# Interleaving an inverse with its transpose, and spreading weight loads and tail zeros, in a delta-rule attention and mixture-of-experts kernel

## The edit

The tiles `inv` and `F` change their layout. Before, the inverse and its transpose lay one behind the other in rows of their own; now they lie interleaved element by element, so that each is read and written at every second element, and one piece of a load brings both (256 or 128 bytes in place of 128 or 64). The raw weights of expert 0 were two DMAs of 1.5 MB behind chunk 8; now they are seven of about 0.4 to 0.5 MB, one behind each of the chunks 2 to 8. The zeros of the tail of `expert_out` were 17 DMAs of 128 rows from a tile `zero` in the attention, from chunk 9 on; now they are eight DMAs of 270 rows from `zpad`, issued in the stage of the experts behind the load of the second tile, and waited for ahead of the loop over tiles.

```diff
--- before.py
+++ after.py
@@ -151,9 +151,9 @@
         qT = [sb(f"qT{i}", [P, H, P]) for i in range(3)]
         KK = [sb(f"KK{i}", [P, U, C]) for i in range(3)]
         PT = [sb(f"PT{i}", [P, U, C]) for i in range(2)]
-        inv = [sb(f"inv{i}", [P, U, 2, C]) for i in range(2)]
-        TT = [t[:, :, 0, :] for t in inv]
-        TN = [t[:, :, 1, :] for t in inv]
+        inv = [sb(f"inv{i}", [P, U, C, 2]) for i in range(2)]
+        TT = [t[:, :, :, 0] for t in inv]
+        TN = [t[:, :, :, 1] for t in inv]
         G16 = sb("G16", [P, U, C // 2])
         G32 = sb("G32", [P, U, C // 2])
         Vp = sb("Vp", [P, U, D])
@@ -173,11 +173,8 @@
         bs = sb("bs", [P, NCH, BK])
         bneg = sb("bneg", [P, NCH, BK])
         Ain = [sb(f"Ain{i}", [P, BK, BK]) for i in range(2)]
-        F = [sb(f"F{i}", [P, 2, BK, 2 * BK]) for i in range(2)]
+        F = [sb(f"F{i}", [P, BK, 2 * BK, 2]) for i in range(2)]
         fprod = [sb(f"fprod{i}", [P, BK * BK]) for i in range(2)]
-        zero = sb("zero", [P, DM])
-        TAIL = (2 * N, ys.shape[0])
-        TAILS = -(-(TAIL[1] - TAIL[0]) // (P * (NCH - 9)))
         gx = sb("gx", [P, BP, DM])
         rt_bank = sb("rt_bank", [P, 2 * TA * E])
         rt = dict(rt)
@@ -195,7 +192,6 @@
         inv_in = [sem(f"inv_in{i}") for i in range(2)]
         made = sem("made")
         masks_made = sem("masks_made")
-        zero_made = sem("zero_made")
         kk_out = sem("kk_out")
         inv_out = sem("inv_out")
         blocks_zeroed = sem("blocks_zeroed")
@@ -203,7 +199,6 @@
         solve_step = sem("solve_step")
         solve0_step = sem("solve0_step")
         solved = sem("solved")
-        tail_cleared = sem("tail_cleared")
         kT_mm = sem("kT_mm")
         kk_mm = sem("kk_mm")
         kq_mm = sem("kq_mm")
@@ -276,15 +271,15 @@
             for blk in range(NBK):
                 at = C * half + BK * blk
                 wide = 2 * BK if blk % 2 == 0 else BK
-                eng.dma_start(inv[x % 2][at:at + BK, :, :, BK * blk:BK * blk + wide].rearrange("t u m s -> t (u m) s"),
+                eng.dma_start(inv[x % 2][at:at + BK, :, BK * blk:BK * blk + wide, :].rearrange("t u s m -> t u (s m)"),
                               bass.AP(img_i.tensor, (2 * blk + half) * U * 4 * BK * BK,
-                                      [[2 * BK, BK], [2 * BK * BK, 2 * U], [1, wide]])).then_inc(inv_in[x % 2], 16)
+                                      [[4 * BK, BK], [4 * BK * BK, U], [1, 2 * wide]])).then_inc(inv_in[x % 2], 16)
 
         STEPS = 2 * BK
 
         def solve(eng, E_, x, step, at):
 
-            A, f, fn = Ain[x % 2], F[x % 2][:, 0, :, 0:BK], F[x % 2][:, 1, :, 0:BK]
+            A, f, fn = Ain[x % 2], F[x % 2][:, :, 0:BK, 0], F[x % 2][:, :, 0:BK, 1]
             eng.wait_ge(diag_in[x % 2], 16 * (x // 2 + 1))
             wait(eng, inv_out, 16 * (x - 1))
             E_.tensor_tensor(A[:, :, :], A[:, :, :], bneg[:, x, :].unsqueeze(2).to_broadcast([P, BK, BK]), ALU.mult).then_inc(step, 1)
@@ -318,7 +313,7 @@
                 sp.dma_start(Ain[x % 2][:, :, :], img_k.rearrange("p (t s) -> p t s", t=BK)).then_inc(diag_in[x % 2], 16)
 
             def inverse_out(x):
-                sp.dma_start(img_i, F[x % 2][:, :, :, :].rearrange("p m t s -> p (m t s)")).then_inc(inv_out, 16)
+                sp.dma_start(img_i, F[x % 2][:, :, :, :].rearrange("p t s m -> p (t s m)")).then_inc(inv_out, 16)
 
             def inverse_blocks_in(x):
                 for half in range(1 if x == 0 else 2):
@@ -358,16 +353,9 @@
                         sp.wait_ge(x0_mm, BP * (c + 1))
                     sp.wait_ge(inv_out, 16 * (y + 1))
                     inverse_blocks_in(y)
-                if c == 8:
-                    for dst, src in first_weights:
-                        sp.dma_start(dst, src).then_inc(raw0_loaded, 16)
-                if c >= 9:
-                    for n in range(TAILS):
-                        at = TAIL[0] + P * (TAILS * (c - 9) + n)
-                        if at < TAIL[1]:
-                            sp.wait_ge(zero_made, 1)
-                            sp.dma_start(ys[at:at + P, :], zero[:, :]).then_inc(tail_cleared, 16)
-            sp.wait_ge(tail_cleared, 16 * ((TAIL[1] - TAIL[0]) // P))
+                if 2 <= c < 2 + len(first_weights):
+                    dst, src = first_weights[c - 2]
+                    sp.dma_start(dst, src).then_inc(raw0_loaded, 16)
 
         @block.gpsimd
         def _(pool):
@@ -405,8 +393,7 @@
             pool.wait_ge(kn_ready, 3)
             for i in range(2):
                 nc.gpsimd.memset(inv[i][:, :, :, :], 0.0).then_inc(blocks_zeroed, 1)
-                nc.gpsimd.memset(F[i][:, :, :, BK:2 * BK], 0.0).then_inc(blocks_zeroed, 1)
-            nc.gpsimd.memset(zero[:, :], 0.0).then_inc(zero_made, 1)
+                nc.gpsimd.memset(F[i][:, :, BK:2 * BK, :], 0.0).then_inc(blocks_zeroed, 1)
 
             for x in range(1, NCH):
                 solve(pool, nc.gpsimd, x, solve_step, STEPS * (x - 1))
@@ -847,7 +834,7 @@
                     couple(c + 1)
 
 
-def mixture(nc, dims_of, w1, w2, w_in, w_out, xs, ys, out, xall, ident, rt, region_rows, raw, raw0_loaded, weights, scattered):
+def mixture(nc, dims_of, w1, w2, w_in, w_out, xs, ys, out, xall, ident, rt, region_rows, raw, raw0_loaded, pieces0, weights, scattered):
     B, H, S, D, E = dims_of
     N = B * S
     C = 64
@@ -907,6 +894,7 @@
         hi_split = sem("hi_split")
         w_ready = sem("w_ready")
         padded = sem("padded")
+        tail_cleared = sem("tail_cleared")
         wout_hi = sem("wout_hi")
 
         def pad(eng, e):
@@ -978,7 +966,7 @@
             def _(act):
                 def split(lo, hi):
                     if lo == 0:
-                        act.wait_ge(raw0_loaded, 32)
+                        act.wait_ge(raw0_loaded, 16 * pieces0)
                     for w in range(lo, hi):
                         part = slice(w * WC // WP, (w + 1) * WC // WP)
                         nc.scalar.copy(whi[0][:, part], raw[:, part]).then_inc(hi0_split, 1)
@@ -1176,6 +1164,9 @@
                 sp.wait_ge(padded, 16 * E)
                 sp.wait_ge(x_filled[JD - 1], 1)
                 load(row)
+                for at in range(2 * N, ys.shape[0], TE):
+                    sp.dma_start(ys[at:at + TE, :].rearrange("(p r) d -> p r d", p=PR), zpad[:, :, :]).then_inc(tail_cleared, 16)
+                sp.wait_ge(tail_cleared, 16 * (ys.shape[0] - 2 * N) // TE)
                 with sp.Fori(2, total) as T:
                     row = number(sp, T + ROW, 0, E * region_rows - TE)
                     sp.wait_ge(x_filled[JD - 1], T)
@@ -1604,7 +1595,7 @@
     img_k = nc.dram_tensor("gram_blocks", (P, 256), F32, kind="Internal").ap()
     img_i = nc.dram_tensor("inverse_blocks", (P, 1024), F32, kind="Internal").ap()
     region_rows = N + TILE
-    rows = -(-(2 * N + E * TILE) // P) * P
+    rows = 2 * N + E * TILE
     xs = nc.dram_tensor("expert_in", (E * region_rows, H * D), F32, kind="Internal").ap()
     ys = nc.dram_tensor("expert_out", (rows, H * D), F32, kind="Internal").ap()
     with ExitStack() as ctx:
@@ -1625,9 +1616,17 @@
             return [(raw[:, 0:half].rearrange("p (j n) -> p j n", j=DM // P), w1[e].rearrange("(j p) n -> p j n", p=P)),
                     (raw[:, half:2 * half].rearrange("p (j n) -> p j n", j=F // P), w2[e].rearrange("(j p) n -> p j n", p=P))]
 
+        def first_weights():
+
+            up = [(raw[:, j * F:(j + 1) * F], w1[0][j * P:(j + 1) * P, :]) for j in range(DM // P)]
+            down = [(raw[:, half + j * DM:half + (j + 2) * DM].rearrange("p (j n) -> p j n", j=2),
+                     w2[0][j * P:(j + 2) * P, :].rearrange("(j p) n -> p j n", p=P)) for j in range(0, F // P, 2)]
+            return up + down
+
         attention(nc, dims_of, q, k, v, beta, gate, noise, img_k, img_i, xs, ys, xall, ident, rt, region_rows, raw, raw0_loaded,
-                  weights(0), scattered)
-        mixture(nc, dims_of, w1, w2, w_in, w_out, xs, ys, out, xall, ident, rt, region_rows, raw, raw0_loaded, weights, scattered)
+                  first_weights(), scattered)
+        mixture(nc, dims_of, w1, w2, w_in, w_out, xs, ys, out, xall, ident, rt, region_rows, raw, raw0_loaded,
+                len(first_weights()), weights, scattered)
 
 
 def laid_out(inputs):
```

## What the kernel has to compute

```python
def _attn_ref(q, k, v, beta):            # B, H, S, D = 4, 8, 768, 48
    k_n = k / (np.linalg.norm(k, axis=-1, keepdims=True) + 1e-06)
    for t in range(S):
        kt, vt, bt = (k_n[:, :, t], v[:, :, t], beta[:, :, t, None])
        y[:, :, t] = np.einsum('bhd,bhde->bhe', q[:, :, t], state)
        v_old = np.einsum('bhde,bhd->bhe', state, kt)
        state = state + bt[:, :, :, None] * np.einsum('bhd,bhe->bhde', kt, vt - v_old)
    return y

def _moe_ref(x, w_gate, w_noise, noise, w1, w2):   # N, D, E, F = 3072, 384, 8, 1024
    noisy_logits = x @ w_gate + np.log1p(np.exp(x @ w_noise)) * noise
    top2 = np.argpartition(-noisy_logits, 2, axis=1)[:, :2]
    ...                                  # softmax over the two
    out[mask] += top2_w[mask, k, None] * (np.maximum(x[mask] @ w1[e], 0.0) @ w2[e])

def _moe2_ref(x, w_in, w_out):           # 384 -> 2048 -> 384
    h = x @ w_in
    return (h * np.clip(h + 3.0, 0.0, 6.0) / 6.0) @ w_out
```

## Where the time went without the edit

| | |
|---|---|
| time, median of 3 runs | 1299.5 us (1295.61 to 1315.32) |
| profiled execution: time, span | 1299.57 us, 1297.6 us |
| TensorE matmul busy | 1203.3 us (93%) |
| VectorE, ScalarE, GpSimd busy | 473.7, 365.3, 427.2 us |
| mean granted TensorE clock | 0.96 |
| DMA | 112308 packets, 113.65 MB; 81655 packets under 512 B |
| attention | from the start to about 338 us |

### Its profile

The page is one execution under the profiler, slowest core; times in us unless marked ns, Lnnn a source line. Parts: engine busy times, 40 slices in busy tenths (PEclk is TensorE's granted clock), DMA queues, the critical chain, the costliest instruction groups (busy, mean ns, idle before and its releaser), DMA issues. The chain is left out here.

```text
span 1297.6 us, 34244 instructions
## 1 busy us (share of the span) xinstructions
PE 1203.3 (93%) x14720; PEld 1144.6 (88%) x14721; DVE 473.7 (37%) x1118; ACT 365.3 (28%) x755; POOL 427.2 (33%) x526
## 2 busy tenths in 40 slices
PE   4899999989579999999999999939999999999998
PEld 4889989889569999999999999938989898989897
DVE  5433433423542323322232232244343434343432
ACT  3222223211512222222222222232232323232322
POOL 3644345365535707072525436141101010100000
PEclk9999999887779999999999999979999999999999
DMA  4445454387264132241314141421111101110101
GB/s 146 83 124 112 85 130 105 71 248 249 105 228 146 45 130 92 96 136 39 135 51 135 38 148 37 137 84 39 37 37 30 43 25 36 36 36 0 24 1 24
DMA packets 112308, 113.65 MB, mean 88 GB/s; under 512 B 81655, under 2 KB 89831, under 8 KB 111825
## 3 DMA queue, kind: packets, MB, share of 16 engines
q1 hardware_dynamic: 93441, 52.59, 15.8%
q0 software_dynamic: 12624, 47.19, 10.7%
q10 hardware_dynamic: 6144, 12.39, 3.1%
HBM read 73.50 MB, written 38.63 MB: 86 GB/s over the span
## 5 line engine op out<-in xcount | busy, mean ns | idle before, releaser
L1271 DVE SCALAR_TENSOR_TENSOR hlo<-mbank,hhi 128x270 fp32r<-128x270 f32 x192 | 84.4, 440 | 321.1 <-ACT hhi L1213 321.1
L1213 ACT ACTIVATE hhi<-mbank 128x270 fp32r<-128x270 f32 x192 | 76.3, 397 | 325.5 <-PE mbank L1323 325.5
L1334 PE MATMUL mbank<-hhi,whi 128*128 128x270 f32 x576 | 167.4, 291 | 0.0
L1334 PE MATMUL mbank<-hlo,whi 128*128 128x270 f32 x576 | 165.6, 288 | 0.0
L1334 PE MATMUL mbank<-hhi,wlo 128*128 128x270 f32 x576 | 165.6, 287 | 0.0
L1146 POOL TENSOR_TENSOR whi<-raw,unit 128x6144 fp32r<-128x6144 f32 x8 | 83.4, 10424 | 245.3 <-PE mbank L1334 228.5
L1522 DVE SCALAR_TENSOR_TENSOR xall<-xall,mbank 128x512 f32<-128x512 f32 x96 | 66.1, 689 | 238.1 <-ACT xall L1458 238.1
L1458 ACT ACTIVATE xall<-mbank,three 128x512 f32<-128x512 f32 x96 | 66.1, 689 | 269.8 <-PE mbank L1557 269.8
L1420 POOL DMA_INDIRECT xall<-expert_out,slots x48 | 48.3, 1006 | 278.7 <-DVE xall L1481 228.1
L1571 PE MATMUL mbank<-whi,ghi 128*128 128x384 f32 x384 | 131.2, 342 | 0.2
L1571 PE MATMUL mbank<-wlo,ghi 128*128 128x384 f32 x384 | 129.9, 338 | 0.0
(11 more groups left out here) (237 smaller groups left out, 2150.1 us busy)
## 6 DMA issues: line engine op xcount, KB each, us to landing
raw<-in_moe_w POOLq DMA_DIRECT2D x14, 1536.0 KB, 11.0
xin<-expert_in SPq DMA_DIRECT2D x25, 405.0 KB, 3.6
expert_out<-xall SPq DMA_DIRECT2D x24, 405.0 KB, 3.2
inverse_blocks<-F SPq DMA_DIRECT2D x12, 512.0 KB, 4.0
qT<-in_q ACTq DMA_DIRECT2D x9, 512.0 KB, 7.0
out<-xall SPq DMA_DIRECT2D x48, 96.0 KB, 2.1
vin<-in_v ACTq DMA_DIRECT2D x10, 384.0 KB, 5.3
kin<-in_k ACTq DMA_DIRECT2D x9, 384.0 KB, 3.9
```

The source lines that it names most:

```text
L1213: nc.scalar.activation(hhi[:, f, :], bank[UB + b][:, 0:TE], ACT.Relu).then_inc(hhi_done[b], 1)
L1271: nc.vector.scalar_tensor_tensor(out=hlo[:, f, :], in0=bank[UB + b][:, 0:TE], scalar=0.0, in1=hhi[:, f, :].bitcast(F32), op0=ALU.max, op1= ...
L1334: last = nc.tensor.matmul(bank[YB + j][:, 0:TE], w[par][:, WH + f * DM + j * P:WH + f * DM + (j + 1) * P], h[:, f, :], start=(f == 0 and n ...
```

## Forecast, written ahead of the run

TensorE was taken to bound the recurrence over chunks, up to about 338 us. Gap 2.4 us plus clock 2.7 and 4.2 us made 9.3, counted as 8: 1299.5 - 8 = 1291.5 us, range 1285 to 1300.

## Measured

New time over old: 0.9956, so close to no change.

| | before | after |
|---|---|---|
| time, median of 13 runs each | 1297.38 us (1292.15 to 1315.32) | 1291.55 us (1286.80 to 1300.10) |
| ratio, 95% interval | | 0.9956, 0.9936 to 0.9977 |
| profiled execution: time, span | 1299.57, 1297.6 us | 1300.1, 1298.1 us |
| DMA packets, under 512 B | 112308, 81655 | 86204, 57007 |

The account below looks back on a forecast made before the run.

Parts of the forecast that it names:

- the burst as the thing to break up: Behind chunk 8, 3 MB of weights then 3.3 MB of zeros; breaking this up gives back at most 9.3 us, counted 8.
- The step: The prediction for the whole change: 8 us faster, 1291.5 us; faster by over 2% 0.04, within 2% 0.91, slower 0.05.
- the slow clock as the burst's: TensorE, 275 to 305 us: slow clock follows from the burst's gaps; 2.7 us in the first window, 4.2 in the second.
- the 4.2 us of clock: TensorE, 295 to 305 us, clock 0.58: at most 4.2 us back with weights spread and zeros gone from here.
- free where they went: Zeros beside the experts' first tiles, behind the second tile's load; a tile takes over 30 us, so nothing counted.
- nothing for the layout: Halved pieces of the inverse loads, issued by the sync engine, have about a chunk of slack; nothing counted.
- The way to end slower: Strided reads of the inverse, 3072 matmuls at 32 ns; half as long again costs 49 us, about 1340 us; given little.

## Looking back

### Why the prediction was right in its time and wrong in its reasons

**The time.** Forecast were 1291.5 us from 1299.5, 8 us faster; measured 1291.55 us from 1297.38, 5.8 us faster (ratio 0.9956, 0.9936 to 0.9977). Timed a second time beside the kernel before, the same change gave 0.9997 (0.9967 to 1.0028). All 25 runs of it against 87 of the kernel before from the later comparisons make it 3.8 us faster, standard error 1.0. The direction stands, the size is half the forecast, and the exact agreement was luck.

**The main cause of the outcome.** The change is three changes that pull in two directions. By a fit over 194 runs of every combination of its parts, the interleaved layout takes 3.0 us off (standard error 0.9), the zeros moved out of the attention 2.6 us (0.9), and the spread weights add 2.8 us (0.8). A further term for layout and spreading together is -4.3 us (1.6): the spreading adds 4.3 us (1.0) in the old layout and nothing that is shown in the new one. What the three share is the work that the DMA engines have while TensorE goes through the chunks. TensorE stops there at places some 127 matmuls apart, for its own next instructions: 219 of 259 such gaps in 11 traces end 1.2 to 1.6 us after a 16 KB packet of kind "instruction" has ended, and where a gap is long, that packet had started late. The low clock can follow a long stop. With 14 more transfers of 512 KB beside the spread pieces the kernel took some 11 us more than with the whole change, and its gaps were 19.8 us in all, where two traces of the whole change have 13.5 and 9.7. This shows that transfers off the critical path cost TensorE time, and by which way. That each of the three parts acts by the same way is only in part shown: the gaps add up to 16.6 us before and to 15.7 and 17.1 with the weights spread alone, which is slower, and to 13.4 with the spreading and the zeros, which is not faster (ratio 1.0017). One trace for each kernel can't order them, as two of the same kernel differ by 3.8 us.

**Failed: the burst as the thing to break up.** The step said that the 3 MB of weights behind chunk 8 cost a gap of 2.39 us and 2.7 us of clock, which the spreading gives back. The gap was the burst's: it is a late packet of instructions, the four traces with the 3 MB in one burst have one such gap of 1.38 to 2.39 us between 278 and 293 us, and the traces with the weights spread none over 0.95 us from 275 to 300 us. But the spreading alone made the kernel slower, 1.0042 (1.0007 to 1.0076) and, timed again, 1.0020 (0.9983 to 1.0056), 4.9 us in all 23 runs (standard error 1.3). What the step left out is that pieces beside earlier chunks hold up instructions too. From 43 to 265 us, gaps of 1 us or longer with no releaser number 1 to 3 in the four traces with the burst, and 1 to 5 in the six with the weights spread and nothing added (8 and 21 in all). With the weights spread alone the gap in the middle of the state products at 157 to 162 us is 1.10 and 1.92 us, 0.82 before.

**Failed: the slow clock as the burst's.** Before, the clock was 0.58 from 295 to 305 us at a DMA share of 1.03, and 4.2 us were counted for it. After, it was 0.50 from 275 to 285 us at a share of 0.51. The slow stretch had begun at 272 us, less than 3 us behind a gap of 1.10 us in which TensorE waited for VectorE. So two neighbouring numbers of one stretch were read as cause and effect, where a slow stretch came without the burst too. (From 275 to 285 us, gap and clock were also added up though they overlap: the lower level began at 279.6 us, 0.8 us before the gap's end.) Over the 194 runs the time and the time lost to the clock (one less the mean granted clock, times the run's time) go together with a correlation of 0.86, and the 87 runs of the kernel before differ by 4.6 us (standard deviation) on the same code: one trace's slow stretches are a draw, and none may be booked in full to what happens beside it. The trace before showed this too, in a clock of 0.68 from 235 to 245 us at a share of 0.69, ahead of the burst. Slow stretches set in behind stops, though not behind each: with more transfers the lower level began within 0.4 us of the end of four gaps of 2.12 to 3.20 us. By the Trainium skill (TensorE: Matmul & The Clock Gate, Part 1: The HAM clock gate) activity releases the throttle, idleness brings it back, and the ratio has two values only; the traces agree, with a granted clock of 0.5 or 1.0 and nothing between, and 3.65 us for 2.12 us on the same 64 matmuls at the lower one.

**Mis-sized: the zeros.** They were part of the 4.2 us of clock in the window from 295 to 305 us. Moving them is worth 2.6 us (0.9) by the fit; alone it gave 0.9996 (0.9964 to 1.0029). Right was that they are free where they went: the stages behind the attention take 959.1 us in both traces, at a DMA share of 0.88 for 0.30 from 385 to 395 us, with TensorE at 10.00 of 10 us. From 375 to 500 us TensorE has no gap in either trace. It also needs few instructions there: 3 packets of them in 125 us, where the attention has 65 in 295 us, so there is little for the zeros to hold up.

**Failed: nothing for the layout.** It was said that its loads have a chunk of slack, so halving their pieces earns nothing. The slack is real: TensorE's waits before and after name no load of the inverse. But the layout takes 25,000 of 112,000 packets out of the queues (112308 to 87732 with the layout alone, for the same 113.65 MB), and the DMA share from 65 to 265 us falls from 0.45 to 0.39. By the fit with one term for each part that is 3.0 us (0.9), with the clock's share taken off each run 2.3 (0.5). Most of it shows beside the spread pieces: without them the layout gives 0.9 us (1.2), with them 5.2 us (0.9 and the further 4.3). The question was put only to the loads' own consumer, not to what else uses the same DMA engines. The Trainium skill (DMA: Bandwidth & Descriptors, Queues, rings and completion order) says that each DMA engine goes round the queues that have work, a packet at a time, and that one queue row is the runtime's, for refills among others. These traces differ from that in having two queues of kind instruction, q8 with 82 packets of 16 KB in both kernels and q14 with 17 smaller ones; TensorE's gaps go by those of q8. That these start late beside other transfers agrees with the taking of turns; what exactly a late one stood behind no run here shows.

**Held: strided reads are nearly free.** The way to end slower was that TensorE takes half as long again to read the interleaved tile, 49 us. (One of the four groups takes 1.20 us and not 2.06, so it would have been 44.) Where the interleaved tile is the operand of the weight loads, 64 matmuls take 2.11 for 2.06 us and 2.12 for 2.07 us; where it is the moving operand they take 1.20 us as before (another such group 2.02 to 2.07 us in both). Two groups in each of 12 chunks make 24 x 0.05 = 1.2 us. The Trainium skill (SBUF — State Buffer, Door 1: The DMA port swizzle, the note on cachelines) has reads of fp32 run free up to a stride of 4 elements; at a stride of 2 the trace agrees for the moving operand and shows 2.4% for the one that goes with the weight loads.

**Open.** Single arms of 12 runs have intervals of 0.3% each way, so 2 to 3 us rest on the fits. That the parts add up is doubtful: spreading with zeros in the old layout had 1.0017 where the simple fit's sum gives 1.0001, and the term for layout with spreading is 2.7 times its standard error. So the split between layout and spreading is less sure than the sum. Layout and zeros without the spreading are 5.6 us below before by the simple fit and 3.5 by the one with the further term; measured were 0.9983 (0.9953 to 1.0014), not told apart from the whole change.

### What to carry to other kernels

Where TensorE goes through many small matmuls, count what all transfers do to it, not only those it waits for: fewer packets can pay even with slack, and spreading a transfer over more of the busy stage can cost more than one burst; large transfers are better put in a stage of long matmuls, where 3.3 MB cost nothing here. A gap without a releaser in the middle of a ready group is worth holding against the packets of instructions. A bundle whose sum is near nothing may hide parts of a few us with opposite signs, so time the parts. Before booking a slow clock to its neighbour, look whether it is slow elsewhere without it, and expect a comparison of 12 or 13 runs with such a clock to be off by a few us: the same change gave 5.8 us once and nothing once.

### What the runs showed of the hardware that was not expected

- TensorE's gaps without a releaser lie at the same places in all traces of one order of work, some 127 matmuls apart, mostly in the middle of a group of matmuls; no trace has a gap at each of them. 219 of 259 end 1.2 to 1.6 us after a 16 KB packet of instructions has ended.
- Their length goes with the transfers beside them: at one place 0.43 us before and 2.12 us with two more transfers of 512 KB per chunk; at another 0.46 and 2.67 us. The packets of instructions ahead of these long gaps took under 1 us and had started late.
- 7.3 MB of transfers from DRAM to DRAM that nobody waits for until the end of the attention made the kernel about 11 us slower, 1.5 us for each MB, in the stage of small matmuls; 3.3 MB of zeros in the stage of large ones, with 3 packets of instructions in 125 us, took nothing.
- Reading at every second fp32 element added 0.05 us to 64 matmuls of 2.06 us where it is the weight load that reads so, and nothing measurable where the moving operand does.
